# Attention on one Trainium2 core: the keep mask and its product become one VectorE instruction, and GpSimd's mask product goes

## The chip, the core and the metric

The kernel runs on one core of a Trainium2 chip. The metric is the device time of one execution in microseconds (us), lower is better. Five engines work side by side: TensorE (PE in the profile, with its weight loads as PEld), VectorE (DVE), ScalarE (ACT), GpSimd (POOL) and SyncE (SP), which here only issues DMAs. They are ordered against each other by semaphores alone. Every instruction in the kernel is written out by hand in its engine's program order; nothing is planned by a scheduler.

## The reference, cut to what matters

Attention over 4 batches x 8 heads, 576 positions, head width 64, with a top-32 filter on every row of scores; two feed-forward layers follow (a routed one and a gated one), which the change does not touch.

```python
scores = scale * np.matmul(q, k.transpose(0, 1, 3, 2))
kth = np.partition(scores, -top_k, axis=-1)[..., -top_k:-top_k + 1]    # top_k = 32
mask = scores >= kth
scores = np.where(mask, scores, -1000000000.0)
scores = scores - np.max(scores, axis=-1, keepdims=True)
attn = np.exp(scores)
attn = attn / (np.sum(attn, axis=-1, keepdims=True) + 1e-09)
out = np.matmul(attn, v)
```

So for each row the 32nd largest score is the threshold, and the product of the mask (score >= threshold) with the exponentials is what multiplies v.

## The kernel before

`build_program` runs `attend_quick` (the attention), `check_quick` (a look at whether the quick way of finding thresholds held), `attend_again` (a slow way for when it did not; it does not run here), then `stage_b` and `stage_c` (routing and the feed-forward layers). Only `attend_quick` is touched.

Its unit is a tile of 128 query rows by 576 key columns in float32. Two heads make a pair, a pair has 9 tiles, there are 16 pairs, so 144 tiles (`TILES`), numbered t. For every tile, in the order of its own data:

- TensorE makes the scores (`scores`, line 437), ScalarE copies them to SBUF (`save_scores`, L297; `score` has 6 buffers, `SB`).
- VectorE looks for the 24 largest: eight MAX8 over 72 columns each (`candidates`, L373) leave 64 candidates per row, and a chain of MAX8 and MATCH_REPLACE8 over those (L378, L384, L392, L402, L407) gives the 24 largest. L412 turns the 24th into an `edge` and releases ScalarE (`edge_ready`).
- ScalarE takes the sign of every score against that edge (`take_sides`, L305, with the sum of the signs as a second output, read by its own small instruction), and it makes the exponentials (`exp`, L316, into `prob`, 3 buffers, `PB`).
- GpSimd multiplies scores and signs (`rest`, L266, into `rests`), so that the scores above the edge drop out.
- VectorE takes the 8 largest of those rests (L389), picks among the 9 sorted values by the sum of signs (L395, "pick", output `thr`: the threshold; its accumulator is read by a DVE_READ_ACCUMULATOR of the same line), and compares all 576 scores with the threshold (L417, a TENSOR_SCALAR, into `rests`, which by then is free; `kept`).
- GpSimd multiplies this mask into the exponentials (`mask`, L271; `masked`).
- TensorE turns the result in five transposes (`turn`, L446), ScalarE copies it out of PSUM (`save_turned`, L322), TensorE multiplies with v (`values`, L455), and ScalarE keeps the sum (`save_out`, L332 to L336).

The engines run these steps for different tiles at the same time. In one pass t of the loops VectorE (`step`, called for t from -3) works the candidates of tile t + 3, the chain and the edge of t + 2, and rest, pick and mask of t, mixed in a fixed order: L378, one candidate, L384, two candidates, L389, L392, L395, one candidate, L402, two, L407, one, L412, one, L417. ScalarE in pass t does the sides of t + 2, the negated maximum of t + 3, the exponentials of t + 2, the output of t - 2, the scores of t + 5 and the turned copy of t. GpSimd alternates `mask(t)` and `rest(t + 2)`. TensorE does `turn(t)`, `values(t - 1)` and, every other pass, the scores of two more tiles.

What orders the parts around the change: GpSimd's `rest(t)` waits for the sides of t (`sided`), for the mask product of tile t - 2 (`masked`, since L417 and `rest` share the two buffers of `rests`) and for the pick of tile t - 1 (`picked`). ScalarE's sides wait for `edge_ready` (line 302), for the buffer of `side` (`rested`) and of `balance` (`picked`). `turn` waits for `masked`. VectorE itself waits for `saved`, `rested`, `sided` and for its own earlier results.

Of the kernel before, what the change touches and what calls it, by code (L numbers as in the profile page):

```python
# [14 lines left out]
ALU = mybir.AluOpType  # L15
# [26 lines left out]
SB = 6  # L42
# [25 lines left out]
def at_least(eng, sem, value):  # L68

    if isinstance(value, int) and value <= 0:  # L70
        return
    eng.wait_ge(sem, value)
# [102 lines left out]
def attend_quick(nc, q_t, k_t, v, bank, ident, x_all, g):  # L175
# [5 lines left out]
    with ExitStack() as ctx:  # L181
        def sem(name):
            return ctx.enter_context(nc.semaphore(name))
# [32 lines left out]
        picked = sem("picked")  # L216
        kept = sem("kept")
        exped = sem("exped")
        masked = sem("masked")
        turned = sem("turned")  # L220
        turned_sb = sem("turned_sb")
        summed = sem("summed")
# [35 lines left out]
        @block.gpsimd  # L258
        def _(pool):
            def rest(t, s):  # L260


                pool.wait_ge(sided, t + 1)
                at_least(pool, masked, t - 1)
                at_least(pool, picked, t)
                pool.tensor_tensor(rests[:, s % 2, :], score[:, s % SB, :], side[:, s % 2, :], ALU.mult).then_inc(rested, 1)  # L266

            def mask(t, s):

                wait_all(pool, (kept, t + 1), (exped, t + 1))  # L270
                pool.tensor_tensor(prob[:, s % PB, 0:S], prob[:, s % PB, 0:S], rests[:, s % 2, :], ALU.mult).then_inc(masked, 1)  # L271

            for par in range(2):
                pool.memset(v_sb[par][:, :, DH:DH + 1], 1.0).then_inc(pads_set, 1)
            pool.memset(prob[:, :, S:QW], 0.0).then_inc(pads_set, 1)
            pool.memset(x_all[:, :, FULL, :], 0.0).then_inc(const_set, 1)
            pool.memset(ident[:, :], 0.0).then_inc(const_set, 1)
            pool.wait_ge(const_set, 2)
            pool.affine_select(out=ident[:, :], in_=ident[:, :], compare_op=ALU.not_equal, fill=1.0, base=0,
                               pattern=[[-1, P]], channel_multiplier=1).then_inc(const_set, 1)  # L280

            pool.iota(g["counts"][:, :], pattern=[[2, TOPK - SURE + 1]], base=S - 2 * TOPK, channel_multiplier=0,
                      allow_small_or_imprecise_dtypes=True).then_inc(const_set, 1)
            pool.wait_ge(const_set, g["N_CONST"])
            rest(0, 0)
            rest(1, 1)
            for t in range(TILES):
                mask(t, t % WRAP)
                if t + 2 < TILES:
                    rest(t + 2, (t + 2) % WRAP)  # L290

        @block.scalar
        def _(act):
# [69 lines left out]
        @block.vector  # L363
        def _(dve):
            def step(t, s, rest, chain, chunks):

                c, sc = t + 2, (s + 2) % WRAP
                a, sa = t + 3, (s + 3) % WRAP
                jc, buf = sc % SB, cand[:, sc % 2, :]

                def candidates(*chunks):
                    for n in chunks:
                        ins = dve.max(cand[:, sa % 2, 8 * n:8 * n + 8], score[:, sa % SB, n * CW:(n + 1) * CW])  # L373
                    return ins

                if chain:
                    wait_all(dve, (cand_done, c + 1))
                    dve.max(top[:, jc, 0:8], buf).then_inc(max_found, 1)  # L378
                if chunks:
                    wait_all(dve, (saved, a + 1))  # L380
                    candidates(0)
                if chain:
                    wait_all(dve, (max_found, c + 1))
                    dve.match_replace(buf, top[:, jc, 0:8], buf, NEG).then_inc(left_two, 1)  # L384
                if chunks:
                    candidates(1, 2)
                if rest:
                    wait_all(dve, (rested, t + 1))
                    dve.max(top[:, s % SB, SURE:TOPK], rests[:, s % 2, :]).then_inc(rest_found, 1)  # L389
                if chain:  # L390
                    wait_all(dve, (left_two, c + 1))
                    dve.max(top[:, jc, 8:16], buf).then_inc(second_found, 1)  # L392
                if rest:
                    wait_all(dve, (rest_found, t + 1), (sided, t + 1))
                    dve.scalar_tensor_tensor(out=pick[:, :], in0=g["counts"][:, :], scalar=balance[:, s % PB:s % PB + 1],  # L395
                                             in1=top[:, s % SB, SURE - 1:TOPK], op0=ALU.is_equal, op1=ALU.mult,
                                             accum_out=g["thr"][:, t:t + 1]).then_inc(picked, 1)
                if chunks:
                    candidates(3)
                if chain:  # L400
                    wait_all(dve, (second_found, c + 1))
                    dve.match_replace(buf, top[:, jc, 8:16], buf, NEG).then_inc(left_three, 1)  # L402
                if chunks:
                    candidates(4, 5)
                if chain:
                    wait_all(dve, (left_three, c + 1))
                    dve.max(top[:, jc, 16:SURE], buf).then_inc(sure_found, 1)  # L407
                if chunks:
                    candidates(6)
                if chain:  # L410
                    wait_all(dve, (sure_found, c + 1))
                    dve.tensor_scalar(g["edge"][:, c:c + 1], top[:, jc, SURE - 1:SURE], EDGE, None, ALU.mult).then_inc(edge_ready, 1)  # L412
                if chunks:
                    candidates(7).then_inc(cand_done, 1)
                if rest:
                    wait_all(dve, (picked, t + 1))
                    dve.tensor_scalar(rests[:, s % 2, :], score[:, s % SB, :], g["thr"][:, t:t + 1], None, ALU.is_ge).then_inc(kept, 1)  # L417

            dve.wait_ge(const_set, g["N_CONST"])
            for t in range(-3, TILES):  # L420
                step(t, t % WRAP, rest=t >= 0, chain=0 <= t + 2 < TILES, chunks=t + 3 < TILES)
            dve.wait_ge(kept, TILES)

        @block.tensor
        def _(pe):
            def scores(unit):

                for t in unit:
                    pe.wait_ge(qk_loaded, (t // NT + 1) * 32)
                    at_least(pe, saved, t - 1)  # L430
                for half in range(2):
                    for t in unit:
                        s = t % WRAP
                        par, j = divmod(s, NT)
                        c, h = divmod(j, 2)
                        rows = slice(h * DH, (h + 1) * DH) if c < FULL else slice(0, P)
                        ins = pe.matmul(score_ps[s % 2][:, half, 0:HALF], q_sb[par][rows, c * P:(c + 1) * P],  # L437
                                        k_sb[par][rows, half * HALF:(half + 1) * HALF], start=True, stop=True)
                        if half == 1:
                            ins.then_inc(scored, 1)  # L440

            def turn(t, s):
                pe.wait_ge(masked, t + 1)
                at_least(pe, turned_sb, t)
                for c in range(KC):
                    ins = pe.transpose(turned_ps[:, c * P:(c + 1) * P], prob[:, s % PB, c * P:(c + 1) * P], ident[:, :])  # L446
                ins.then_inc(turned, 1)

            def values(t, s):
                pe.wait_ge(turned_sb, t + 1)  # L450
                pe.wait_ge(v_loaded, (t // NT + 1) * 64)
                at_least(pe, out_saved, t - 1)
                for c in range(KC):
                    k = P if c < FULL else TAIL
                    ins = pe.matmul(out_ps[s % 2], prob_t[0:k, s % 2, c, :], v_sb[s // NT][0:k, c, :],  # L455
                                    start=(c == 0), stop=(c == KC - 1))
                ins.then_inc(summed, 1)

            pe.wait_ge(const_set, g["N_CONST"])
            pe.wait_ge(pads_set, 3)  # L460
            first_of = {i * NT + u[0]: [i * NT + j for j in u] for i in range(PAIRS) for u in UNITS}
            for t in range(0, 6, 2):
                scores(first_of[t])
            for t in range(TILES):
                turn(t, t % WRAP)
                if t >= 1:
                    values(t - 1, (t - 1) % WRAP)
                if t + 6 in first_of:
                    scores(first_of[t + 6])
            values(TILES - 1, (TILES - 1) % WRAP)  # L470
# [1130 lines left out]
```

## Time and profile before

| | |
|---|---|
| time, three executions | 1136.60, 1136.62, 1136.92 us (median 1136.62) |
| span of the profiled execution, first to last instruction | 1135.6 us (about 1.0 us less than the time of an execution, which takes in what lies around the span) |
| attention (`attend_quick`), within the span | 0 to about 532 us |
| VectorE busy, 60 to 480 us | 420.00 of 420 us |
| GpSimd busy, same stretch | 331.83 of 420 us |
| ScalarE busy, same stretch | 350.06 of 420 us |
| TensorE busy, same stretch | 311.58 of 420 us |
| TensorE clock granted, same stretch | 1.00 of full speed |

The page of the profile gives for every engine its busy time; a timeline lists instructions by their start, with their duration, and in brackets how long the engine was idle before one and which instruction ended that idle time. A record of VectorE runs on about 0.08 us past the start of the next instruction, so what an instruction takes out of the engine's time is read from start to start. An instruction that is held up after it has been issued counts as busy for all of that time: it has a longer duration and no idle time before it.

### The profile page before, as it was taken

The page shows a single profiled execution, that of the slowest core. Times are in us where ns is not written, and L with a number is a line of the kernel's source. Part 1 is how long each engine was busy: PE and PEld are TensorE (multiplying, and loading weights), DVE is VectorE, ACT ScalarE, POOL GpSimd, SP SyncE. Part 2 cuts the span into 40 slices and gives each one's busy share as a digit, 9 for nine tenths or more (in the row PEclk, how much of TensorE's full clock was granted, in tenths as well). Part 3 has the DMA queues.
Part 4 walks back from the last instruction along what each step waited for, and adds up shares of the span by engine and source line. Part 5 has one row for each costly group of instructions (what it writes and reads, how often), then busy time and mean ns, then how long its engine had stood idle before and what let it go on. Part 6 is the DMA issues. An engine that isn't in the chain of part 4 may idle for free. (4 is left out here: it accounts for less than half of the span.)

```text
span 1135.6 us, 21100 instructions
## 1 busy us (share of the span) xinstructions
PE 923.3 (81%) x6187; PEld 784.4 (69%) x6187; DVE 782.8 (69%) x3404; ACT 566.9 (50%) x1298; POOL 520.3 (46%) x452
## 2 busy tenths in 40 slices
PE   5777777777777777775846899999999999999985
PEld 3656565655656565654536789898888989888874
DVE  6999999999999999995973352443525344352523
ACT  5888888888888888884312221212212122331211
POOL 4777777777777777775532011111111111441101
PEclk9999999999999999999875899999999999999997
DMA  2001111101011111000813001000010002200000
GB/s 67 29 29 33 33 34 34 33 12 34 23 33 34 33 34 34 12 1 3 314 55 133 8 13 38 10 28 18 18 31 15 28 18 92 92 18 25 13 10 8
DMA packets 38187, 43.56 MB, mean 38 GB/s; under 512 B 24785, under 2 KB 24785, under 8 KB 38098
## 3 DMA queue, kind: packets, MB, share of 16 engines
q1 hardware_dynamic: 34738, 32.06, 8.9%
q0 software_dynamic: 3360, 10.49, 2.8%
q8 instruction: 35, 0.57, 0.2%
q14 instruction: 54, 0.44, 0.1%
HBM read 70.84 MB, written 9.96 MB: 71 GB/s over the span
## 5 line engine op out<-in xcount | busy, mean ns | idle before, releaser
L373 DVE MAX8 cand<-score 128x8 f32<-128x72 f32 x1152 | 227.9, 223 | 8.1 <-ACT score L297 8.1
L266 POOL TENSOR_TENSOR rests<-score,side 128x576 f32<-128x576 f32 x144 | 203.3, 1412 | 62.2 <-DVE pick L395 51.1
L271 POOL TENSOR_TENSOR prob<-prob,rests 128x576 f32<-128x576 f32 x144 | 202.3, 1405 | 56.7 <-DVE rests L417 56.7
L446 PE MATMUL bank<-ident,prob 128*128 128x128 f32 x720 | 111.3, 286 | 137.1 <-POOL prob L271 137.1
L455 PE MATMUL bank<-v_sb,prob_t 128*128 128x129 f32 (+1 forms) x1440 | 213.1, 285 | 0.0
L446 PEld LDWEIGHTS bank<-ident,prob 128*128 128x128 f32 x720 | 76.9, 142 | 185.9 <-POOL prob L271 185.9
L455 PEld LDWEIGHTS bank<-v_sb,prob_t 128*128 128x128 f32 (+1 forms) x1440 | 183.2, 190 | 17.6 <-issue 0.2
L322 ACT ACTIVATE prob_t<-bank 128x640 f32<-128x640 f32 x144 | 101.6, 705 | 86.2 <-PE bank L446 86.1
L417 DVE TENSOR_SCALAR rests<-score,bounds 128x576 f32<-128x576 f32 x144 | 130.6, 907 | 0.1
L437 PE MATMUL bank<-k_sb,q_sb 64*128 64x288 f32 (+1 forms) x576 | 115.6, 434 | 7.7 <-DMA k_sb<-k_t 6.3
L305 ACT ACTIVATE side<-score,bounds 128x576 f32<-128x576 f32 x144 | 110.7, 769 | 2.2 <-DVE bounds L412 2.2
L316 ACT ACTIVATE prob<-score,neg_max 128x576 f32<-128x576 f32 x144 | 109.7, 762 | 0.1
L389 DVE MAX8 top<-rests 128x8 f32<-128x576 f32 x144 | 107.0, 743 | 3.2 <-POOL rests L266 3.2
L1246 POOL TENSOR_SCALAR stat<-stat 128x1 f32<-128x1 f32 x20 | 4.5, 227 | 213.1 <-DVE stat L1401 213.0
L297 ACT ACTIVATE score<-bank 128x576 f32<-128x576 f32 x144 | 93.0, 647 | 9.6 <-PE bank L437 7.6
L1478 PE MATMUL bank<-h_t_hi,w_hi 128*128 128x256 f32 x320 | 90.4, 282 | 4.6 <-DVE w_lo L1453 4.6
L1478 PE MATMUL bank<-x_t_hi,w_hi 128*128 128x256 f32 x320 | 91.5, 286 | 1.4 <-DVE x_t_lo L1360 1.4
L1304 ACT ACTIVATE e<-bank,stat 128x1024 f32<-128x1024 f32 x20 | 24.2, 1209 | 136.7 <-DVE stat L1386 136.7
L1478 PE MATMUL bank<-x_t_hi,w_lo 128*128 128x256 f32 x320 | 90.6, 283 | 0.0
L1478 PE MATMUL bank<-x_t_lo,w_hi 128*128 128x256 f32 x320 | 90.5, 283 | 0.0
L1478 PE MATMUL bank<-h_t_hi,w_lo 128*128 128x256 f32 x320 | 90.4, 282 | 0.0
L1478 PE MATMUL bank<-h_t_lo,w_hi 128*128 128x256 f32 x320 | 90.1, 282 | 0.0
(179 smaller groups left out, 1982.7 us busy)
## 6 DMA issues: line engine op xcount, KB each, us to landing
raw<-w SPq DMA_DIRECT2D x22, 2048.0 KB
q_sb<-q_t SPq DMA_DIRECT2D x16, 320.0 KB, 2.9
k_sb<-k_t SPq DMA_DIRECT2D x16, 288.0 KB, 3.3
v_sb<-v SPq DMA_DIRECT2D x32, 128.0 KB, 2.3
x_rows<-x_n SPq DMA_DIRECT2D x16, 256.0 KB
win_sb<-w_in SPq DMA_DIRECT2D x1, 2048.0 KB, 9.2
wout_sb<-w_out SPq DMA_DIRECT2D x1, 2048.0 KB, 14.5
v_sb<-v SPq DMA_DIRECT2D x32, 16.0 KB, 2.2
```

Of the source, the lines that this page charges most:

```text
L266: pool.tensor_tensor(rests[:, s % 2, :], score[:, s % SB, :], side[:, s % 2, :], ALU.mult).then_inc(rested, 1)
L271: pool.tensor_tensor(prob[:, s % PB, 0:S], prob[:, s % PB, 0:S], rests[:, s % 2, :], ALU.mult).then_inc(masked, 1)
L305: act.activation(side[:, s % 2, :], score[:, s % SB, :], ACT.Sign, bias=g["edge"][:, t:t + 1], scale=-EDGE_SCALE, accum_out=balance[:, s % ...
L316: act.activation(prob[:, s % PB, 0:S], score[:, s % SB, :], ACT.Exp, bias=neg_max[:, s % SB:s % SB + 1], scale=SCALE).then_inc(exped, 1)
L322: act.activation(prob_t[:, s % 2, :, :].rearrange("p c q -> p (c q)"), turned_ps[:, 0:QW], ACT.Copy).then_inc(turned_sb, 1)
L373: ins = dve.max(cand[:, sa % 2, 8 * n:8 * n + 8], score[:, sa % SB, n * CW:(n + 1) * CW])
L389: dve.max(top[:, s % SB, SURE:TOPK], rests[:, s % 2, :]).then_inc(rest_found, 1)
L417: dve.tensor_scalar(rests[:, s % 2, :], score[:, s % SB, :], g["thr"][:, t:t + 1], None, ALU.is_ge).then_inc(kept, 1)
L437: ins = pe.matmul(score_ps[s % 2][:, half, 0:HALF], q_sb[par][rows, c * P:(c + 1) * P], k_sb[par][rows, half * HALF:(half + 1) * HALF], st ...
L446: ins = pe.transpose(turned_ps[:, c * P:(c + 1) * P], prob[:, s % PB, c * P:(c + 1) * P], ident[:, :])
L455: ins = pe.matmul(out_ps[s % 2], prob_t[0:k, s % 2, c, :], v_sb[s // NT][0:k, c, :], start=(c == 0), stop=(c == KC - 1))
L1478: ins = pe.matmul(dst, lhs[a][:, c, l_at], rhs[b][:, c, r_at], start=(c == 0 and n == 0), stop=(c == chunks - 1 and n == len(parts) - 1))
```

## The change

`rests` is no longer used for the mask. Line 417's TENSOR_SCALAR (score >= threshold, one tensor in) becomes a SCALAR_TENSOR_TENSOR (score >= threshold, times `prob`, two tensors in, written over `prob`), which also waits for the exponentials. GpSimd's `mask` and the semaphore `masked` go; `turn` on TensorE waits for `kept`. GpSimd's `rest(t)` waits for the sides of t and for L389 of tile t - 2 (`rest_found`), and no longer for a mask product or a pick. The orders of VectorE, ScalarE and TensorE stay.

```diff
             def rest(t, s):
                 pool.wait_ge(sided, t + 1)
-                at_least(pool, masked, t - 1)
-                at_least(pool, picked, t)
+                at_least(pool, rest_found, t - 1)
                 pool.tensor_tensor(rests[:, s % 2, :], score[:, s % SB, :], side[:, s % 2, :], ALU.mult).then_inc(rested, 1)
-
-            def mask(t, s):
-
-                wait_all(pool, (kept, t + 1), (exped, t + 1))
-                pool.tensor_tensor(prob[:, s % PB, 0:S], prob[:, s % PB, 0:S], rests[:, s % 2, :], ALU.mult).then_inc(masked, 1)
...
-            rest(0, 0)
-            rest(1, 1)
             for t in range(TILES):
-                mask(t, t % WRAP)
-                if t + 2 < TILES:
-                    rest(t + 2, (t + 2) % WRAP)
+                rest(t, t % WRAP)
...
                 if rest:
-                    wait_all(dve, (picked, t + 1))
-                    dve.tensor_scalar(rests[:, s % 2, :], score[:, s % SB, :], g["thr"][:, t:t + 1], None, ALU.is_ge).then_inc(kept, 1)
+                    wait_all(dve, (picked, t + 1), (exped, t + 1))
+                    dve.scalar_tensor_tensor(out=prob[:, s % PB, 0:S], in0=score[:, s % SB, :], scalar=g["thr"][:, t:t + 1],
+                                             in1=prob[:, s % PB, 0:S], op0=ALU.is_ge, op1=ALU.mult).then_inc(kept, 1)
...
             def turn(t, s):
-                pe.wait_ge(masked, t + 1)
+                pe.wait_ge(kept, t + 1)
```

## Rows read from the trace of the kernel before

**Rows 1.** Windows, middle of the attention; busy us (x instructions), then clock, DMA share, GB/s

```profile
core 0: us, PE busy (x) PEld busy (x) DVE busy (x) ACT busy (x) POOL busy (x), PEclk, DMA share, GB/s
60.00:480.00 420.00, 311.58 (x2242) 251.88 (x2242) 420.00 (x2359) 350.06 (x839) 331.83 (x236) 1.00 0.10 30
```

**Rows 2.** Groups by line, 60 to 480 us: busy us, mean ns, idle before

```profile
L266 POOL TENSOR_TENSOR rests<-score,side 128x576 f32<-128x576 f32 x118 | 166.4, 1410 | 41.7 <-DVE pick L395 41.7
...
L417 DVE TENSOR_SCALAR rests<-score,bounds 128x576 f32<-128x576 f32 x118 | 107.4, 910 | 0.0
```

**Rows 3.** Timeline, a steady pass: start us, duration us, engine, instruction

```profile
202.38 0.22 DVE L395 SCALAR_TENSOR_TENSOR pick<-counts,balance,top 128x9 f32<-128x9 f32 x1
...
202.53 0.08 DVE L395 DVE_READ_ACCUMULATOR pick<-counts,balance,top 128x1 f32 x1
...
202.78 1.41 POOL L266 TENSOR_TENSOR rests<-score,side 128x576 f32<-128x576 f32 x1 [0.35 <-DVE pick L395]
...
203.28 0.70 ACT L322 ACTIVATE prob_t<-bank 128x640 f32<-128x640 f32 x1 [0.64 <-PE bank L446]
203.40 0.14 DVE L412 TENSOR_SCALAR bounds<-top 128x1 f32<-128x1 f32 x1
...
203.59 0.91 DVE L417 TENSOR_SCALAR rests<-score,bounds 128x576 f32<-128x576 f32 x1
203.88 0.77 ACT L305 ACTIVATE side<-score,bounds 128x576 f32<-128x576 f32 x1
204.43 0.21 DVE L378 MAX8 top<-cand 128x8 f32<-128x64 f32 x1
...
204.59 1.41 POOL L271 TENSOR_TENSOR prob<-prob,rests 128x576 f32<-128x576 f32 x1 [0.39 <-DVE rests L417]
204.68 0.20 ACT L311 ACTIVATE neg_max<-top 128x1 f32<-128x1 f32 x1
...
205.16 0.74 DVE L389 MAX8 top<-rests 128x8 f32<-128x576 f32 x1
...
205.95 0.22 DVE L395 SCALAR_TENSOR_TENSOR pick<-counts,balance,top 128x9 f32<-128x9 f32 x1
...
206.05 0.77 PE L446 MATMUL bank<-ident,prob 128*128 128x128 f32 x5 [1.49 <-POOL prob L271]
...
206.85 0.70 ACT L322 ACTIVATE prob_t<-bank 128x640 f32<-128x640 f32 x1 [0.65 <-PE bank L446]
```

**Rows 4.** Timeline, the first passes of the attention

```profile
13.84 0.76 ACT L305 ACTIVATE side<-score,bounds 128x576 f32<-128x576 f32 x1
...
14.84 1.40 POOL L266 TENSOR_TENSOR rests<-score,side 128x576 f32<-128x576 f32 x1 [11.11 <-ACT side L305]
...
17.23 0.08 DVE L395 DVE_READ_ACCUMULATOR pick<-counts,balance,top 128x1 f32 x1
...
18.09 0.14 DVE L412 TENSOR_SCALAR bounds<-top 128x1 f32<-128x1 f32 x1
...
18.27 0.78 ACT L305 ACTIVATE side<-score,bounds 128x576 f32<-128x576 f32 x1 [2.19 <-DVE bounds L412]
```

**Rows 5.** Timeline, the last passes of the attention

```profile
518.12 1.40 POOL L271 TENSOR_TENSOR prob<-prob,rests 128x576 f32<-128x576 f32 x1 [0.40 <-DVE rests L417]
...
519.20 0.34 DVE L395 SCALAR_TENSOR_TENSOR pick<-counts,balance,top 128x9 f32<-128x9 f32 x1
519.47 0.07 DVE L395 DVE_READ_ACCUMULATOR pick<-counts,balance,top 128x1 f32 x1
...
520.11 1.32 DVE L417 TENSOR_SCALAR rests<-score,bounds 128x576 f32<-128x576 f32 x1
...
526.20 0.52 DVE L417 TENSOR_SCALAR rests<-score,bounds 128x576 f32<-128x576 f32 x1
...
528.25 0.77 PE L446 MATMUL bank<-ident,prob 128*128 128x128 f32 x5
```

**Rows 6.** Groups by line, VectorE, whole span: other instructions with two tensors in

```profile
L1395 DVE SCALAR_TENSOR_TENSOR e<-e,stat,bank 128x1024 f32<-128x1024 f32 x20 | 25.6, 1281 | 2.3
...
L1004 DVE TENSOR_TENSOR x_all<-tile_of,slot_no 128x612 f32<-128x612 f32 x1 | 0.8, 796 | 0.0
```

More of the change, by code:

```diff
@@ L218, in attend_quick @@
         exped = sem("exped")
-        masked = sem("masked")
         turned = sem("turned")
```

## The prediction, made before the changed kernel ran

> **What bounds the kernel now.** I read the busy table by stretches first. In the middle of the attention VectorE is busy for all of its time, while TensorE, ScalarE and GpSimd each have room [rows 1]. 118 tiles pass in those 420 us, 3.56 us a tile. After the attention the kernel is bound by other things, which the change leaves alone, so the question is what a tile costs VectorE.
>
> "Busy" needs a second look, and the groups by line give the reason. L417 reads one tensor of 576 columns and takes 910 ns [rows 2], yet L389, which also passes over 576 columns, takes 0.74 us [rows 3], and the last L417 of all, with no GpSimd instruction beside it, takes 0.52 us [rows 5]. The timeline shows where the rest is from: GpSimd's L266 runs from 202.78 to 204.19, L417 is issued into it at 203.59 and ends at 204.50, 0.31 behind L266's end [rows 3]. I read this as L417 being held until GpSimd is done. So about 0.39 us of each L417 (0.91 - 0.52) is a wait that is counted as work. The loop that sets the pace is then closed through both engines: pick's accumulator read 202.53, L266 0.25 later and 1.41 long, L417 released, L378 at 204.43 (0.24 behind L266's end), pick at 205.95 (1.52 later), its accumulator read 0.15 on: 0.25 + 1.41 + 0.24 + 1.52 + 0.15 = 3.57. That is the pass.
>
> **The change, part by part.** *L417 itself.* From start to start it takes 204.43 - 203.59 = 0.84 us of VectorE now [rows 3]. The new instruction reads two tensors and a per-row scalar. Its price at 576 columns is not in the trace, so I bound it. MAX8 goes from 0.21 us at 64 columns to 0.74 at 576, which is 1.03 ns a column [rows 3]. The same kind of instruction with a per-row scalar takes 1281 ns at 1024 columns [rows 6], less 448 columns x 1.03 is 820 ns; from the other end, pick takes 0.22 us at 9 columns [rows 3], plus 567 x 1.03 is 805 ns. A record overlaps its successor by about 0.08 us, so 0.73 to 0.74 from start to start. Below: L389's 0.74 us record, 0.66. TENSOR_TENSOR at 612 columns, 796 ns [rows 6], less 36 columns is 759, 0.68. Above: 0.84, if it were no better than what it replaces. I take 0.735, the row of the same kind, which saves 0.84 - 0.735 = 0.10 us a pass.
>
> By the Trainium skill (VectorE: DVE Perf Modes, "The perf-mode tier table (the rule you actually need)"), a float32 tensor_scalar between SBUF tiles goes at twice the rate of a float32 operation with two tensors, so this edit makes the instruction dearer, not cheaper. The trace agrees on the work (0.52 us alone against my 0.82); the rule by itself would add 0.30 us a pass, and it is the 0.39 us of waiting that turns the sign. It is the third rival below.
>
> *Its extra wait, for the exponentials.* Behind it stand all of VectorE's later candidates. ScalarE makes the exponentials of a tile two passes ahead of its mask (in pass t those of t + 2), so it costs nothing; without that cover it would cost up to a ScalarE pass.
>
> *GpSimd's mask product.* 1.41 us a pass goes, and with it the hop of 0.39 before it [rows 3]. TensorE's turn follows the new L417 directly: about 0.82 + 0.05 behind its start, where it now comes at 206.05 - 203.59 = 2.46. In the steady pass this is hidden, as TensorE and ScalarE are not the bound. But it moves ScalarE: each pass it waits 0.64 us for TensorE ahead of the turned copy L322 [rows 3], and this wait goes.
>
> *What is late next.* The sides L305 now start at 203.88, which is 0.29 after L417's start, because ScalarE is still in L322 (203.28 + 0.60); the edge from L412 has been there for 0.3 us. Where ScalarE is free, the sides start 0.18 after L412 [rows 4], and L412 stands 0.19 ahead of L417: so 0.01 before L417's start. Is it free? L311 waits for L378 (0.25 behind it, [rows 3]); from L311 to the earliest start of L322 is 206.85 - 0.65 - 204.68 = 1.52, and L322 takes 0.60 more. With L378 at 0.735 this is 0.735 + 0.25 + 1.52 + 0.60 = 3.10 after L417's start, and the next sides are due at 3.45. Free, by 0.35 us.
>
> *GpSimd's rest.* It loses its waits for mask and pick, so it starts as soon as the sides are in: 1.00 behind their start (14.84 - 13.84, [rows 4]), thus 0.99 after L417's start, and ends at 0.99 + 1.41 = 2.40. Two consequences. The new L417 ends at 0.82, before it: the two don't meet, and L417's wait is gone rather than moved. But pick comes at 0.735 + 1.52 = 2.26, into the end of the rest. Pick is held by GpSimd just as L417 was: at 519.20 it takes 0.34 us in place of 0.22, and its accumulator read starts at 519.47, 0.05 before the end of L271 at 519.52 [rows 5]. Held, the accumulator read would start at 2.40 - 0.05 = 2.35; unheld at 2.26 + 0.15 = 2.41. So it is not held, by 0.06 us. From there to the next L417 is 203.59 - 202.53 = 1.06 us [rows 3]. VectorE's own pass: 2.41 + 1.06 = 3.47 us (that is 3.56 - 0.10 with rounding: I use 3.46). The loop over the rest: 2.35 + 1.06 = 3.41 us. The first is longer and sets the pace.
>
> By the Trainium skill (SBUF — State Buffer, "Who interferes with whom"), VectorE in a two-port mode, and VectorE with two SBUF inputs against a GpSimd instruction that reads SBUF, exclude each other for the whole instruction. The trace agrees (L417 and pick both end with the GpSimd instruction), and by this rule the new L417 would be held as well if a rest ran into it.
>
> *Sum.* From the first L417 (18.30) to that of pass 140 (517.13) there are 140 passes: 140 x 0.10 = 14.0 us. Start: the second rest now follows the first at once (14.84 + 1.40 + 0.05 = 16.29) and ends at 17.70, so the first pick is held and its accumulator read goes from 17.23 [rows 4] to 17.65: a loss of 0.4 us. End: from L417 at 520.11 to the last turn at 528.25 are 8.14 us [rows 5]. After: one pass whose pick is held to 2.35, with about 0.1 to the next L417; one without candidates, 0.735 + 0.66 + 0.15 + 0.1 = 1.65; then 0.87 to the turn: 5.0 us, perhaps 0.2 more for TensorE's product in between. A gain of about 3.0. In all 14.0 - 0.4 + 3.0 = 16.6 us. The profiled span of 1135.6 goes to 1119.0; executions take 1.0 us more than the span, the median being 1136.62, so the time is 1120.0 us.
>
> **The rivals.** *(a) Cheaper than its kind.* If the new L417 takes 0.66 to 0.68 as the rows without a scalar do, VectorE's pass is 3.39 to 3.41, pick comes into the rest, and the loop over the rest sets 3.41: 140 x 0.15 = 21 us and the ends, 1113 us. For it speaks L389; against it both rows with a per-row scalar.
>
> *(b) Pick held by the rest: slower.* If the sides stay where they are now, 0.29 after L417's start, the rest runs to 0.29 + 1.00 + 1.41 = 2.70, pick's accumulator read starts at 2.65, and the pass is 2.65 + 1.06 = 3.71 us: 140 x 0.15 = 21 us more, less 3 at the end, 1155 us. It decides from the point where the sides start more than 0.06 us later than I reckon; it breaks even where they are 0.16 late (2.35 + 0.16 + 1.06 = 3.57). For it: the margin is small, and one row alone gives the hop of 1.00. Against it: ScalarE's 0.35 us of room, and that L322's wait is for TensorE's turn, which comes 1.6 us earlier.
>
> *(c) The wait is no wait.* If L417's 0.91 us were its own work, or the new instruction were held as long, the dearer work is added: (0.82 - 0.52) x 140 = 42 us, 1176 us. Against it: 0.52 us where GpSimd is idle, and the end 0.31 behind L266's.
>
> *(d) Nothing gained in the pass.* The new L417 takes 0.84, or pick is held by 0.15 us; only the end gains: 1134 us.
>
> **How the numbers follow.** Forecast 0.70, (a) 0.14, (b) 0.07, (c) 0.02, (d) 0.07. The forecast's own bounds are passes of 3.43 to 3.50, 1115 to 1126 us. With (a) in and half of what lies between the forecast and (d), the range is 1112 to 1129 us; what is left out are (b), (c) and most of (d). A measurement of this kernel tells about 0.2%, 2.3 us, from no change. Faster by more: the forecast, (a) and a little over half of (d), which lies at the bound, 0.88; within: the rest of (d), 0.03; slower: (b) and (c), 0.09.
>
> **What would show it.** L417 as SCALAR_TENSOR_TENSOR at 800 to 820 ns with little spread; L378 0.735 behind it; the steady pass at 3.46 us; the sides 0.18 behind L412 and the rest 1.0 behind the sides; pick still at 0.22 to 0.24 us; GpSimd's busy time down by 202 us; ScalarE's wait ahead of L322 gone and one for L412 or L378 in its place; VectorE still busy throughout. A pick of 0.3 us or more says (b); an L417 near 0.74 with the pass at 3.41 says (a); an L417 over 0.9 says that it meets the rest, and the forecast is wrong.

## The result and the profile after

The changed kernel takes 1119.38 us (median of four, 1119.09 to 1119.8) against 1136.61 us before (1136.49 to 1136.92): ratio 0.985, 95% interval 0.9836 to 0.9864, 17.2 us faster. Timed again later beside other kernels it took 1119.24 us. The prediction was 1120.0 us in a range of 1112 to 1129.

The profiled execution took 1119.09 us with a span of 1117.4 us. In the changed file the new instruction is L404 (L417 before), the sides are L292 (L305), the rest is L262 (L266), pick is L382 (L395), L399 is the edge (L412), L365 and L376 are L378 and L389, and the turn is L434 (L446).

The busy time by stretches, in the middle of the attention (columns as in [rows 1]):

```profile
core 0: us, PE busy (x) PEld busy (x) DVE busy (x) ACT busy (x) POOL busy (x), PEclk, DMA share, GB/s
60.00:465.00 405.00, 309.04 (x2226) 248.88 (x2224) 405.00 (x2342) 353.69 (x834) 165.41 (x117) 1.00 0.11 31
```

VectorE is busy for all of its time, as in [rows 1]; GpSimd fell from 79% of the stretch to 41%. The groups by line of the same stretch answer to [rows 2]:

```profile
L262 POOL TENSOR_TENSOR rests<-score,side 128x576 f32<-128x576 f32 x117 | 165.4, 1414 | 238.9 <-ACT side L292 238.9
...
L404 DVE SCALAR_TENSOR_TENSOR prob<-score,bounds,prob 128x576 f32<-128x576 f32 x118 | 94.5, 801 | 0.0
L292 ACT ACTIVATE side<-score,bounds 128x576 f32<-128x576 f32 x118 | 91.6, 776 | 36.1 <-DVE bounds L399 36.1
...
L382 DVE SCALAR_TENSOR_TENSOR pick<-counts,balance,top 128x9 f32<-128x9 f32 x117 | 26.1, 223 | 0.0
```

The new instruction, with the product in it, takes 801 ns where the comparison alone took 910. Over the whole kernel its shortest record is 798 ns and its longest 819; the old one went from 519 to 1325. GpSimd, which had waited for pick, now waits for the sides, and the sides wait for the edge. A steady pass in the timeline (start us, duration us), to lay beside [rows 3]:

```profile
200.52 0.08 DVE L382 DVE_READ_ACCUMULATOR pick<-counts,balance,top 128x1 f32 x1
...
201.39 0.14 DVE L399 TENSOR_SCALAR bounds<-top 128x1 f32<-128x1 f32 x1
...
201.57 0.78 ACT L292 ACTIVATE side<-score,bounds 128x576 f32<-128x576 f32 x1 [0.34 <-DVE bounds L399]
201.59 0.80 DVE L404 SCALAR_TENSOR_TENSOR prob<-score,bounds,prob 128x576 f32<-128x576 f32 x1
...
202.31 0.22 DVE L365 MAX8 top<-cand 128x8 f32<-128x64 f32 x1
202.45 0.53 PEld L434 LDWEIGHTS bank<-ident,prob 128*128 128x128 f32 x5 [0.86 <-DVE prob L404]
...
202.52 1.41 POOL L262 TENSOR_TENSOR rests<-score,side 128x576 f32<-128x576 f32 x1 [2.04 <-ACT side L292]
...
203.83 0.22 DVE L382 SCALAR_TENSOR_TENSOR pick<-counts,balance,top 128x9 f32<-128x9 f32 x1
203.98 0.70 ACT L309 ACTIVATE prob_t<-bank 128x640 f32<-128x640 f32 x1
203.98 0.08 DVE L382 DVE_READ_ACCUMULATOR pick<-counts,balance,top 128x1 f32 x1
```

L404 to L365 is 0.72 us, where L417 to L378 was 0.84. The rest starts at 202.52, after L404 has ended at 202.39, so the two never meet. It ends at 203.93, and pick, issued at 203.83, still takes 0.22 us. The turned copy L309 no longer waits for TensorE; ScalarE waits 0.34 us for the edge instead. In whole: from the first L404 at 18.44 to that of pass 140 at 502.22, 483.78 us against 498.83 before, 3.456 us a pass against 3.563.

The two ends of the attention, in the timeline:

```profile
14.66 2.76 POOL L262 TENSOR_TENSOR rests<-score,side 128x576 f32<-128x576 f32 x2 [10.93 <-ACT side L292]
...
16.89 0.55 DVE L382 SCALAR_TENSOR_TENSOR pick<-counts,balance,top 128x9 f32<-128x9 f32 x1
...
505.18 0.82 DVE L404 SCALAR_TENSOR_TENSOR prob<-score,bounds,prob 128x576 f32<-128x576 f32 x1
...
506.70 0.97 DVE L382 SCALAR_TENSOR_TENSOR pick<-counts,balance,top 128x9 f32<-128x9 f32 x1
...
507.72 0.82 DVE L404 SCALAR_TENSOR_TENSOR prob<-score,bounds,prob 128x576 f32<-128x576 f32 x1
...
508.45 0.75 DVE L376 MAX8 top<-rests 128x8 f32<-128x576 f32 x1
...
509.24 0.23 DVE L382 SCALAR_TENSOR_TENSOR pick<-counts,balance,top 128x9 f32<-128x9 f32 x1
...
509.52 0.82 DVE L404 SCALAR_TENSOR_TENSOR prob<-score,bounds,prob 128x576 f32<-128x576 f32 x1
...
510.60 0.76 PE L434 MATMUL bank<-ident,prob 128*128 128x128 f32 x5
```

The first two rests run back to back, and the first pick is held by the second of them (0.55 us). At the end pick is held again (0.97 us), and yet the last turn comes 5.42 us after L404 at 505.18, against 8.14 before [rows 5].

The account closes: `check_quick` starts at 514.97 in place of 532.63, 17.66 us earlier. Of these 15.05 come from 140 passes, 2.75 from the end, and 0.14 are lost at the start. The rest of the kernel took 602.4 us against 603.0.

### The profile page after: what moved, and what is told of

The parts are those of the page before. It is cut to its first block and busy times, and to the rows that moved or that the text cites. A ratio compares the mean times of both kernels' runs of the same rounds, so it can differ in the third digit from the quotient of the medians.

```text
span 1117.4 us, 20955 instructions
## 1 busy us (share of the span) xinstructions
PE 921.9 (83%) x6187; PEld 782.7 (70%) x6187; DVE 768.3 (69%) x3404; ACT 573.1 (51%) x1298; POOL 318.2 (28%) x308
## 5 line engine op out<-in xcount | busy, mean ns | idle before, releaser
L262 POOL TENSOR_TENSOR rests<-score,side 128x576 f32<-128x576 f32 x144 | 203.5, 1414 | 300.4 <-ACT side L292 300.4
L434 PE MATMUL bank<-ident,prob 128*128 128x128 f32 x720 | 111.3, 286 | 119.6 <-DVE prob L404 119.6
L434 PEld LDWEIGHTS bank<-ident,prob 128*128 128x128 f32 x720 | 76.9, 142 | 168.1 <-DVE prob L404 167.8
L292 ACT ACTIVATE side<-score,bounds 128x576 f32<-128x576 f32 x144 | 111.7, 776 | 46.4 <-DVE bounds L399 46.4
L404 DVE SCALAR_TENSOR_TENSOR prob<-score,bounds,prob 128x576 f32<-128x576 f32 x144 | 115.4, 801 | 0.1
L425 PE MATMUL bank<-k_sb,q_sb 64*128 64x288 f32 (+1 forms) x576 | 104.6, 434 | 7.8 <-DMA k_sb<-k_t 6.2
L376 DVE MAX8 top<-rests 128x8 f32<-128x576 f32 x144 | 107.0, 743 | 1.9 <-POOL rests L262 1.9
L309 ACT ACTIVATE prob_t<-bank 128x640 f32<-128x640 f32 x144 | 101.1, 702 | 1.8 <-PE bank L434 1.8
L1348 DVE TENSOR_TENSOR y_t_lo<-bank,y_t_hi 128x256 fp32r<-128x256 f32 x40 | 17.0, 425 | 96.6 <-ACT y_t_hi L1273 96.6
L1466 PE MATMUL bank<-wout_hi,ln_t_hi 128*128 128x512 f32 x160 | 65.4, 409 | 12.7 <-DVE ln_t_lo L1406 12.7
```

What stands on the lines that cost most here:

```text
L292: act.activation(side[:, s % 2, :], score[:, s % SB, :], ACT.Sign, bias=g["edge"][:, t:t + 1], scale=-EDGE_SCALE, accum_out=balance[:, s % ...
L309: act.activation(prob_t[:, s % 2, :, :].rearrange("p c q -> p (c q)"), turned_ps[:, 0:QW], ACT.Copy).then_inc(turned_sb, 1)
L404: dve.scalar_tensor_tensor(out=prob[:, s % PB, 0:S], in0=score[:, s % SB, :], scalar=g["thr"][:, t:t + 1], in1=prob[:, s % PB, 0:S], op0=A ...
L1466: ins = pe.matmul(dst, lhs[a][:, c, l_at], rhs[b][:, c, r_at], start=(c == 0 and n == 0), stop=(c == chunks - 1 and n == len(parts) - 1))
```

## The experiments

The theory: VectorE sets the pace, but its busy time held 0.39 us a pass of waiting for GpSimd. The float32 comparison L417, and VectorE's instructions with two tensors from SBUF (pick, the new L404), cannot run beside GpSimd's product of two SBUF tensors, and whichever is issued second waits. The change won because it keeps them apart, and lost part of that by a dearer instruction. The rivals: that VectorE's work itself became less, that fusing the two operations is the gain, or that pick is not tied to GpSimd.

**The comparison alone, with nothing beside it.** L404 without the product, of the changed kernel:

```diff
-                    dve.scalar_tensor_tensor(out=prob[:, s % PB, 0:S], in0=score[:, s % SB, :], scalar=g["thr"][:, t:t + 1],
-                                             in1=prob[:, s % PB, 0:S], op0=ALU.is_ge, op1=ALU.mult).then_inc(kept, 1)
+                    dve.tensor_scalar(flags[:, :], score[:, s % SB, :], g["thr"][:, t:t + 1], None, ALU.is_ge).then_inc(kept, 1)
```

> The changed kernel with L404 put back to the comparison alone (one tensor in, written to a tile of its own that nobody reads): the mask's product is left out, so the exponentials go on unmasked. Theory: L404 costs 0.44 us of VectorE from start to start when no GpSimd instruction overlaps it (record 0.52), so pick would be due 2.11 us after L404's start, but the rest runs until 2.34 and holds it, and the second bound shows: pass 2.29 + 1.07 = 3.36 us, pick's record about 0.4 us, 13 us under the changed kernel, 1106 us. If pick were not held: pass 3.18, 1081 us. If the 0.91 us of the old L417 were its own work: pass 3.57, 1135 us.

Groups by line of VectorE, 60 to 440 us, and then part of a steady pass from the timeline:

```profile
L405 DVE TENSOR_SCALAR flags<-score,bounds 128x576 f32<-128x576 f32 x113 | 56.3, 499 | 0.0
L383 DVE SCALAR_TENSOR_TENSOR pick<-counts,balance,top 128x9 f32<-128x9 f32 x114 | 47.5, 416 | 0.0
...
200.40 1.42 POOL L263 TENSOR_TENSOR rests<-score,side 128x576 f32<-128x576 f32 x1 [1.94 <-ACT side L293]
...
201.43 0.42 DVE L383 SCALAR_TENSOR_TENSOR pick<-counts,balance,top 128x9 f32<-128x9 f32 x1
...
201.78 0.08 DVE L383 DVE_READ_ACCUMULATOR pick<-counts,balance,top 128x1 f32 x1
```

113 passes in 380 us are 3.36 us each, and `check_quick` starts at 500.13, 14.8 us earlier than in the changed kernel. So the same comparison that took 910 ns takes 499 here; the other 0.41 us was waiting. VectorE has 0.30 us a pass less to do than in the changed kernel (L405 starts 0.42 before its successor, the fused L404 0.72), but the pass is only 0.10 shorter: pick takes back the other 0.20 (its record is 0.42 in place of 0.22), held until GpSimd's rest ends at 201.82. The second bound of the prediction, 3.41, is there, at 3.36. The time, 1054.6 us, is far below the 1106 expected, and most of that is not from the attention: the rest of the kernel took 551.9 us against 602.4, as with other attention values the routed layer did fewer matmuls (288 of x with w_hi against 320), which the expectation had not thought of.

**Later sides.** To find the point from which pick is held, the sides were made later in two sizes. First a wait for the last candidates:

```diff
                 act.wait_ge(edge_ready, t + 1)
+                if 2 <= t < TILES - 1:
+                    act.wait_ge(cand_done, t + 2)
```

> The changed kernel with one wait more: ScalarE's sides wait for the last MAX8 over the candidates, which ends 0.09 us after L404's start; the sides start 0.15 us later than in the changed kernel. It looks for the point from which the rest holds pick. Theory: pick has 0.10 us of room, so it is held for 0.05 us: pass 3.51 us, pick's record 0.27 us, 1126 us. If the hold comes in from the first delay (no room): pass 3.61, 1140 us. If there is more room than 0.15 us: 1119 us.

then a copy ahead of the sides:

```diff
+                act.activation(spare[:, s % 6, :], score[:, s % SB, 0:300], ACT.Copy)
                 act.activation(side[:, s % 2, :], score[:, s % SB, :], ACT.Sign, bias=g["edge"][:, t:t + 1],
```

> The changed kernel with a ScalarE copy of 300 columns to a spare tile ahead of each sides instruction, which makes the sides and so GpSimd's rest about 0.31 us later; ScalarE keeps 0.2 us of room. Theory (pick is held by the rest, margin 0.10 us): pass 3.46 + 0.21 = 3.67 us, pick's record 0.43 us, 1149 us. Rival, GpSimd does not hold pick and the rest has a pass of room: no change, 1119 us.

They took 1133.22 us (ratio to before 0.9975, 0.9964 to 0.9985) and 1154.67 us (1.0164, 1.0147 to 1.0181). From the timeline of the first:

```profile
199.61 0.80 DVE L406 SCALAR_TENSOR_TENSOR prob<-score,bounds,prob 128x576 f32<-128x576 f32 x1
199.77 0.78 ACT L294 ACTIVATE side<-score,bounds 128x576 f32<-128x576 f32 x1 [0.63 <-DVE bounds L401]
...
200.72 1.42 POOL L262 TENSOR_TENSOR rests<-score,side 128x576 f32<-128x576 f32 x1 [2.13 <-ACT side L294]
...
201.85 0.31 DVE L384 SCALAR_TENSOR_TENSOR pick<-counts,balance,top 128x9 f32<-128x9 f32 x1
...
203.16 0.80 DVE L406 SCALAR_TENSOR_TENSOR prob<-score,bounds,prob 128x576 f32<-128x576 f32 x1
```

The sides are 0.18 us later against L406 than in the changed kernel, pick takes 0.31 us and the pass 3.55, 0.10 more (3.553 against 3.456 over 140 passes). With the copy the sides are 0.35 later (200.66 against L406 at 200.33), pick takes 0.46 and the pass 3.70, 0.24 more. Both give nearly the same room: 0.18 - 0.10 and 0.35 - 0.24, that is 0.08 to 0.11 us. Beyond it the pass grows almost as the delay does (0.14 us for 0.17 more on the sides), though nothing waits in name and VectorE shows no idle time. The first expectation had the room right and the delay too small (0.15 for 0.18), so it came 7 us too low; the second had 0.31 for 0.35 and came 6 us too low.

**The fused instruction with the old wait.** Of the changed kernel:

```diff
                 at_least(pool, rest_found, t - 1)
+                at_least(pool, picked, t)
```

> The changed kernel with one wait of before put back: GpSimd's rest waits for the pick of the tile before. So the rest starts 0.25 us behind pick's accumulator read and ends 1.66 behind it, and L404, issued 1.07 behind it, runs into it. Theory: an instruction with two SBUF tensors in is held like the old one: 0.60 us of waiting, 0.20 of it inside the fixed part, pass 3.46 + 0.40 = 3.86 us, L404's record 1.2 us, 1175 us. Rival: only the old form (one tensor in, at the doubled rate) is held: L404 stays at 0.80 us, 1119 us.

It took 1177.1 us (1.0361, 1.0343 to 1.0378), within 2 us of the theory. Timeline:

```profile
198.65 1.40 POOL L263 TENSOR_TENSOR rests<-score,side 128x576 f32<-128x576 f32 x1 [2.45 <-DVE pick L383]
...
199.46 1.20 DVE L405 SCALAR_TENSOR_TENSOR prob<-score,bounds,prob 128x576 f32<-128x576 f32 x1
```

L405 is issued into the rest, which ends at 200.05, and itself ends at 200.66; passes are 3.86 us apart. So the new form is held by GpSimd as the old one was. By the Trainium skill (SBUF — State Buffer, "Who interferes with whom"), a VectorE instruction with two SBUF inputs excludes a GpSimd instruction that reads SBUF; the trace agrees, 1204 ns here against 801 apart. The one instruction, put in without the freed wait, makes this kernel 41 us slower than before.

**The freed wait without the fused instruction.** The other half alone, of the kernel before:

```diff
                 at_least(pool, masked, t - 1)
-                at_least(pool, picked, t)
```

> The kernel before with one wait dropped: GpSimd's rest no longer waits for the pick of the tile before, so it follows the mask product at once; everything else is as before. Pick is then issued just before the mask product ends and the rest follows. Theory with pick first in line: the old L417 is held by the rest for its last 0.3 us, pass = 0.31 + 0.08 + 1.41 + 0.04 + 1.41 = 3.25 us, 1093 us. Theory with the rest first in line: pick is held for all of it, pass 4.47 us, 1265 us. Rival, that the wait did not matter because VectorE's work is the bound: 1136 us.

It took 1108.13 us (0.975, 0.9734 to 0.9767): faster than the changed kernel. The repetition, on the same chip as the changed kernel:

> The kernel before with the one wait dropped, timed again beside the changed kernel on the same chip. Expected as in its first runs: 1108 us, pass 3.36 us, 11 us under the changed kernel.

> The changed kernel itself, on the same chip as the other runs of this call: 1119 us, pass 3.456 us.

1107.63 us (0.9747, 0.9733 to 0.976) against 1119.24 (0.9847, 0.9833 to 0.986): 11.6 us between them. Timeline of the first of the two runs (L270 is the mask product, L265 the rest, L394 pick, L416 the comparison):

```profile
199.66 0.70 DVE L416 TENSOR_SCALAR rests<-score,bounds 128x576 f32<-128x576 f32 x1
...
200.44 1.41 POOL L270 TENSOR_TENSOR prob<-prob,rests 128x576 f32<-128x576 f32 x1 [0.39 <-DVE rests L416]
...
201.80 0.22 DVE L394 SCALAR_TENSOR_TENSOR pick<-counts,balance,top 128x9 f32<-128x9 f32 x1
...
201.95 0.08 DVE L394 DVE_READ_ACCUMULATOR pick<-counts,balance,top 128x1 f32 x1
202.00 1.41 POOL L265 TENSOR_TENSOR rests<-score,side 128x576 f32<-128x576 f32 x1
...
203.02 0.70 DVE L416 TENSOR_SCALAR rests<-score,bounds 128x576 f32<-128x576 f32 x1
...
489.25 1.40 POOL L270 TENSOR_TENSOR prob<-prob,rests 128x576 f32<-128x576 f32 x1 [0.39 <-DVE rests L416]
...
490.34 0.34 DVE L394 SCALAR_TENSOR_TENSOR pick<-counts,balance,top 128x9 f32<-128x9 f32 x1
...
490.61 0.08 DVE L394 DVE_READ_ACCUMULATOR pick<-counts,balance,top 128x1 f32 x1
...
490.80 1.41 POOL L265 TENSOR_TENSOR rests<-score,side 128x576 f32<-128x576 f32 x1
```

Pick is issued 0.05 us before the mask product ends and takes its 0.22 us unhindered; GpSimd's rest starts 0.15 behind the mask product, at 202.00. The expectation had 0.04 there. It looks as if pick kept the rest back, but the trace speaks against it. The gap is 0.13 to 0.15 us in all 142 passes in which a rest follows a mask product, also at 490.80, where pick had been issued 0.31 before the mask product's end (490.65) and its accumulator read started 0.04 before it; the rest is there 0.19 behind that read and not 0.05. The two first rests of the attention, with no mask product between them, have no gap (2.76 us for both). What is the same each time is that the rest still waits, by `masked`, for the mask product right ahead of it on GpSimd; that this wait is the 0.15 is read from these rows, and no run here took it out. So pick and the rest were never in line together, and which of the two would go first was not tested. The pass is closed through GpSimd: 0.39 from the end of the rest to the mask product, 1.41, 0.15 and 1.41 are the 3.36 us; the 0.11 that the expected 3.25 lacked is the 15 us between 1093 and 1108. L416 is still held, but by 0.2 us instead of 0.4 (704 ns against 499 free). Of the three expected outcomes it is the one in which pick is not held, and the rival that the wait did not matter is out.

**Taken apart on VectorE.** Both halves stay on VectorE, as two instructions:

```diff
+                    dve.tensor_scalar(flags[:, s % 2, :], score[:, s % SB, :], g["thr"][:, t:t + 1], None, ALU.is_ge).then_inc(flagged, 1)
+                    dve.wait_ge(flagged, t + 1)
+                    dve.tensor_tensor(prob[:, s % PB, 0:S], prob[:, s % PB, 0:S], flags[:, s % 2, :], ALU.mult).then_inc(kept, 1)
```

> The changed kernel with the one instruction taken apart again, both halves on VectorE: the comparison into a tile of its own, then a TENSOR_TENSOR of 576 columns with prob. It prices the fusion. Theory: 0.44 + 0.68 us in place of 0.72, and some 0.1 us for the wait between the two; the rest is pushed back behind the second but stays clear of pick. Pass 3.46 + 0.40 to 0.50 = 3.86 to 3.96 us, 1176 to 1190 us. Rival, that fusion is worth only an instruction's fixed part (0.14 us): 1139 us.

It took 1190.7 us (1.0477, 1.0463 to 1.0491), and `check_quick` starts 70.9 us later than in the changed kernel, 0.49 us a tile, the upper end of what was expected. From its timeline:

```profile
200.35 0.50 DVE L406 TENSOR_SCALAR flags<-score,bounds 128x576 f32<-128x576 f32 x1
...
200.89 0.76 DVE L408 TENSOR_TENSOR prob<-prob,flags 128x576 f32<-128x576 f32 x1
...
201.27 1.64 POOL L264 TENSOR_TENSOR rests<-score,side 128x576 f32<-128x576 f32 x1 [2.30 <-ACT side L294]
...
201.56 0.22 DVE L367 MAX8 top<-cand 128x8 f32<-128x64 f32 x1
```

The two take 1.21 us from start to start (0.54 + 0.67) where the fused one takes 0.72. So fusing is worth 0.49 us a pass to someone who wants both operations on VectorE; it is not where the gain over the kernel before comes from, since that had the product on GpSimd. And here GpSimd is the one held: L264 is issued into L408 and takes 1.64 us in place of 1.41.

## Why the prediction was right, and where it was off

*What bounds the kernel.* Right, and shown: the old L417's record held 0.4 us of waiting (499 to 519 ns free, 910 in the pass). Its rival, that the 0.91 us were work, is out by the comparison alone. From start to start the free comparison takes 0.42 us where it took 0.84, so 0.42 us a pass were to be had, and 0.30 of them went to the dearer instruction.

*Price of the new instruction.* Predicted 800 to 820 ns and 0.735 from start to start; 801 and 0.72. The pass fell by 0.107 us rather than 0.10, so 140 of them gave 15.05 us in place of 14.0. The way to it, an instruction of the same kind with a per-row scalar, scaled by the columns, was better than the nearest row of equal width (0.66).

*The waits.* The exponentials cost nothing, the mask product's time was hidden, ScalarE's wait for TensorE went and one for the edge came, with the sides 0.18 us behind it: all as forecast, in the steady timeline. The rest started 0.95 behind the sides, where 1.00 had been read from one early row.

*Pick's room.* Forecast 0.06 us, measured 0.08 to 0.11 by the two delays: the time from the sides to the rest, just named, is the size that was off. The mechanism of the slower rival is real: 0.35 us on the sides turn the gain into a loss of 18.5 us. Its break-even was put at 0.16 us; with 0.18 the pass is still 3.55 against 3.56, so it lies near 0.2, and the time is 3 us under before, most of it from the end of the attention (2.6).

*The ends.* The start cost 0.14 us, not 0.4; against L376 the accumulator read came 0.33 later, near the forecast, and in this execution the sides began 0.19 earlier (13.65 for 13.84). That is no gain of the change: in another execution of the changed kernel the first L404 comes at 18.62 and not at 18.44. The end gave 2.75, not 3.0: the last turn came 5.42 us after L404 of pass 141 instead of 5.0 to 5.2. The sides start 0.11 after that L404 rather than before it, since the candidate between the edge and it is missing there. The pass without candidates took 1.80 us (507.72 to 509.52) for the 1.65 forecast, as pick comes 0.79 behind L376 there (508.45 to 509.24) and not 0.66. And the last turn waits for TensorE's product (from 509.19, 1.47 long), the 0.2 that the forecast had allowed for.

*Sum.* 17.66 us of attention in place of 16.6, and 0.5 more in the part that the change leaves alone; what lies around the span was 1.7 us rather than 1.0. The 1.0 came from the span of one execution and the median of others; where span and time are of the same execution of the kernel before, they are 1134.4 and 1136.16 us, 1.8 apart. These partly cancel, so that 1119.4 comes so near to 1120.0 is in part luck.

*What the prediction did not see.* It weighed the change as a whole, with no price for the dropped wait alone. The halves are worth -28 us (the wait) and +41 us (the instruction with the wait kept), and together -17. With GpSimd freed of its wait, giving VectorE the product costs 11.6 us.

## What to carry to other kernels

When VectorE is busy all the time, compare an instruction's duration in the pass with the same one where GpSimd is idle: the difference is a wait that no view of waits names, and taking it away may need only another moment for GpSimd's instruction. Split a change that moves work and also drops a wait into its two halves before keeping both; here the dropped wait alone was the better kernel. And before giving one engine less to do, reckon what the next instruction in line then runs into, as pick did.

## What the runs showed of the hardware that was not expected

- An instruction that is held ends sooner after its release than it takes alone. The comparison ends 0.31 us after the end of GpSimd's instruction against 0.50 to 0.52 alone, the fused one 0.61 (200.66 - 200.05) against 0.80. So a hold of 0.6 us cost the pass 0.40.
- Holding goes both ways and by order of issue: GpSimd's rest, issued into VectorE's TENSOR_TENSOR L408, was stretched from 1.41 to 1.64 us. In these runs a hold shows on either engine as a longer record and not as a gap.
- A GpSimd instruction that waits by a semaphore for the one right ahead of it on GpSimd started 0.13 to 0.15 us behind its end, and two without such a wait between them ran without a gap (2.76 us for two of 1.40).
